# A new order in front of the first attention head, and a table of chunk rows, in a clustered attention and two-MoE kernel

## The chip, the cores and the metric

The kernel runs on one NeuronCore of one Trainium2 chip. The metric is device time in microseconds, the median of several executions; lower is better. All times below are microseconds unless marked ns.

## What is computed

The reference has three parts, each fed by the one before:

```python
# 1. clustered attention: B=2, H=8, S=768, D=64, 16 clusters per head
q_assign, k_assign = argmax(q_n @ c_n.T), argmax(k_n @ c_n.T)        # normalised rows
scores = where(q_assign == k_assign, scale * q @ k.T, -1e9)
attn = softmax(scores);  x = attn @ v                                # -> 1536 tokens x 512
# 2. top-1 mixture of experts: 8 experts, 512 -> 1024 -> 512
expert_idx = argmax(xn @ en.T / tau);  gate = softmax(...)[expert_idx]
out[mask] = gate * (relu(x[mask] @ w1[e]) @ w2[e])
# 3. one dense layer with a rational activation: 512 -> 2048 -> 512
h = x @ w_in;  g = P(h) / (1 + |b0||h| + |b1|h*h + 1e-6);  y = g @ w_out
```

## The kernel before

It is one program in which every engine has its own hand-written stream, held together by semaphores. Matrix products of float32 precision are made of float32r parts: each operand is cut into a high part (`w_high`, `XH`, `HH`, `PTH`) and a low part (`w_low`, `XL`, `HL`, `PTL`), and products of high with high, high with low and low with high are added up.

**Attention.** 16 heads (batch times head), each of 6 query tiles of 128 rows. `steps` on each engine does two heads with 6 steps each. In step i of head h, TensorE transposes the probabilities of tile i (line 423, six transposes of `PR`, which wait for `exp_done`), forms the scores of tile i+2 (`scores`, lines 382 and 383; from i = 4 on those are tiles 0 and 1 of head h+1), and does one part of the preparation of the next head (`prep_part`: parts 0 and 1 transpose q and k, line 356; parts 2 and 3 multiply with the cluster centers, line 364, 12 products of 32 columns in all; part 4 transposes the one-hot rows, line 369) and of the products with v (`values`, lines 397 and 398). ScalarE turns scores into `PR` (line 683), copies the transposed tile to `PTH` (line 710), q and k to `T` (line 670) and the one-hot rows to `OHT` (line 675). VectorE subtracts for `PTL` (line 1120), takes the row maximum `NM` (`rowmax`, line 1033) and runs `one_hots`, five small instructions (lines 1043 to 1051, for m = 0 to 4). GpSimd makes the operands of the scores out of `T` (`operands`, lines 904 to 921), the parts of v (`v_parts`, lines 931 and 933) and, once `OHT` is there, the mask rows of the operands (`mask_rows`, lines 939 and 942); the scores of tile 0 of head g wait for mask row B and the first 128 columns of mask row A of that head.

**The prologue.** Before `steps(0)` TensorE does head 0's preparation by hand. `idle(n)` issues n products of a zero tile (`junk`, 128 x 512 bf16, line 458) into a PSUM bank; nothing reads the result. VectorE scales the centers (line 1020), makes `ident_b` and `EB` (lines 1022 and 1024), then the two subtractions that complete head 0's operands (lines 1027 and 1029), then `one_hots(0, 0..4)`, then a chain of small instructions for the expert embeddings (`inverse_norms`, `rtau`, `edup`, up to line 1164), then `rowmax(0,0,0)` and `rowmax(0,0,1)`. The first score product waits for both subtractions (`first_dve`), two ScalarE copies (`first_act`) and the mask rows.

**Router and experts.** VectorE counts tokens per expert and writes `table` (first chunk, end chunk and first row of each expert). GpSimd scatters the rows, sorted by expert, to `xs_dram` with 12 indirect DMAs (`rows_sent`). Tokens are processed in chunks of 256 (`CH`); every expert has at least one. SyncE's queue loads each chunk (`load_chunk`, line 297) into the one buffer `xs`, after the chunk before it has been scaled (`xs_scaled`), and the weights of expert e+2 after expert e is through (`used_up`, `load_expert`, lines 244 and 251). On VectorE `low_piece` (line 1104) cuts the low part of one of eight pieces of an expert's weights, `cut_chunk` (line 1269) that of a chunk, and line 1277 makes `HL`.

## Time and profile before

| | us |
|---|---|
| median of 3 runs (790.11, 792.35, 792.65) | 792.35 |
| the profiled execution | 793.0 |
| its span | 791.2 |
| TensorE matmul busy | 751.8 (95%) |
| VectorE busy | 619.0 (78%) |
| ScalarE busy | 463.2 (59%) |
| GpSimd busy | 368.7 (47%) |
| DMA queue of SyncE and ScalarE | 24.2% of 16 engines' span |

The span is counted from the first instruction. Attention takes it up to about 290 us, the router up to 314, the experts up to 512 and the last layer the rest. A row of the timeline gives start, duration, engine, line, operation, what is written and read, the shape and the count, and in brackets the idle time before it and what ended it. A row of the chain gives start, time on the chain, and the work. A row of the windows gives the stretch, its length, the busy time (and count) of TensorE's matmuls, its weight loads, VectorE, ScalarE and GpSimd, the granted TensorE clock, the DMA share and GB/s.

### The profile page before, as it was taken

What the parts mean: (1) busy time and instruction counts of PE and PEld (TensorE: products, weight loads), DVE (VectorE), ACT (ScalarE), POOL (GpSimd) and SP (SyncE); (2) the same over time, 40 slices, a digit from 0 to 9 for tenths busy, and PEclk for the clock granted to TensorE, in tenths of its full rate; (3) what the DMA queues carried; (4) which work ended last, traced back from release to release, by engine and by line L of the source; (5) the groups of instructions that cost most, each with busy time, mean ns of one, the idle gap of its engine ahead of it and who ended that gap; (6) DMA issues with size and microseconds to landing.
All of it is one profiled execution on the core that took longest, in us unless ns stands there. A gap on an engine that the chain in (4) does not pass through costs nothing.

```text
span 791.2 us, 15464 instructions
## 1 busy us (share of the span) xinstructions
PE 751.8 (95%) x5361; PEld 701.3 (89%) x5363; DVE 619.0 (78%) x1010; ACT 463.2 (59%) x889; POOL 368.7 (47%) x337
## 2 busy tenths in 40 slices
PE   7899999999999974999999999799999999999997
PEld 4899999999889963999999999789999999999995
DVE  4688888888988877865677666999987878787774
ACT  4677888778778862222122221267876767667673
POOL 3567766776556406844435532832231313222232
PEclk9799999999999996999999999999999999999999
DMA  9321111111121048476445765700000000000000
GB/s 266 80 51 31 31 40 42 38 30 40 30 93 57 1 156 291 128 244 210 165 166 185 242 215 185 255 13 1 1 28 1 27 1 1 27 0 27 0 27 27
DMA packets 70150, 68.29 MB, mean 86 GB/s; under 512 B 31704, under 2 KB 55128, under 8 KB 70112
## 3 DMA queue, kind: packets, MB, share of 16 engines
q1 hardware_dynamic: 67104, 60.31, 24.2%
q0 software_dynamic: 2080, 7.29, 2.5%
q8 instruction: 19, 0.31, 0.2%
q10 hardware_dynamic: 928, 0.23, 0.1%
q14 instruction: 19, 0.16, 0.1%
HBM read 56.99 MB, written 10.83 MB: 86 GB/s over the span
## 4 chain that ended last, share of the span: by engine, by line
PE 54%; issue 23%; DVE 9%; POOL 8%; ACT 2%; DMA 2%; POOLq 0%; SPq 0%; DVEq 0%; ACTq 0%
PE PS L423 8%; PE PS L540 7%; PE PS L542 7%; PE PS L541 7%; POOL HL L981 6%; PE PS L397 4%; PE PS L382 4%; PE PS L398 4%; PE PS L383 4%; PE PS L364 2%; PE PS L406 2%; DVE w_low L1104 2%; DMA w_raw<-in_moe_w_in 1%; POOL out L990 1%; PE PS L458 1%
## 5 line engine op out<-in xcount | busy, mean ns | idle before, releaser
L540 PE MATMUL PS<-XH,w_high 128*128 128x256 f32 x640 | 182.1, 284 | 6.1 <-DVE XL L1322 4.1
L542 PE MATMUL PS<-XH,w_low 128*128 128x256 f32 x640 | 181.9, 284 | 0.0
L541 PE MATMUL PS<-XL,w_high 128*128 128x256 f32 x640 | 181.7, 284 | 0.0
L901 POOL TENSOR_SCALAR w_high<-w_raw 128x1024 fp32r<-128x1024 f32 x80 | 113.7, 1444 | 94.0 <-DMA w_raw<-in_moe_w 76.4
L981 POOL TENSOR_TENSOR HL<-U,HH 128x512 fp32r<-128x512 f32 x48 | 62.6, 1304 | 188.6 <-ACT HH L836 188.6
L540 PEld LDWEIGHTS PS<-XH,w_high 128*128 128x128 f32 x640 | 123.4, 193 | 9.1 <-DVE XL L1322 4.3
L541 PEld LDWEIGHTS PS<-XL,w_high 128*128 128x128 f32 x640 | 123.4, 193 | 1.7
L1120 DVE TENSOR_TENSOR PTL<-PS,PTH 128x384 fp32r<-128x384 f32 x192 | 98.2, 552 | 33.1 <-ACT PTH L710 32.4
L542 PEld LDWEIGHTS PS<-XH,w_low 128*128 128x128 f32 x640 | 123.3, 193 | 0.0
L1104 DVE TENSOR_TENSOR w_low<-w_raw,w_high 128x1024 fp32r<-128x1024 f32 x80 | 120.6, 1547 | 1.3 <-POOL w_high L901 1.2
L710 ACT ACTIVATE PTH<-PS 128x384 fp32r<-128x384 f32 x192 | 84.1, 490 | 44.1 <-PE PS L423 42.7
L1033 DVE TENSOR_REDUCE NM<-PS 128x1 f32<-128x768 f32 x96 | 91.0, 949 | 3.4 <-PE PS L383 3.4
L683 ACT ACTIVATE PR<-PS,NM 128x768 f32<-128x768 f32 x96 | 87.2, 908 | 3.4 <-DVE NM L1033 3.4
L423 PE MATMUL PS<-consts,PR 128*128 128x128 f32 x576 | 83.1, 282 | 4.3 <-ACT PR L683 4.3
L540 PE MATMUL PS<-w_high,HH 128*128 128x512 f32 x192 | 75.5, 393 | 1.8 <-POOL HL L981 1.8
L423 PEld LDWEIGHTS PS<-consts,PR 128*128 128x128 f32 x576 | 68.3, 147 | 9.7 <-ACT PR L683 3.8
L541 PE MATMUL PS<-w_low,HH 128*128 128x512 f32 x192 | 75.2, 392 | 0.0
L382 PE MATMUL PS<-B,A 128*128 128x512 f32 x192 | 74.1, 386 | 0.7 <-POOL A L942 0.7
L542 PE MATMUL PS<-w_high,HL 128*128 128x512 f32 x192 | 74.7, 389 | 0.0
L540 PE MATMUL PS<-HH,w_high 128*128 128x256 f32 x256 | 73.1, 286 | 0.0
L542 PE MATMUL PS<-HH,w_low 128*128 128x256 f32 x256 | 72.4, 283 | 0.0
L541 PE MATMUL PS<-HL,w_high 128*128 128x256 f32 x256 | 72.4, 283 | 0.0
(199 smaller groups left out, 1667.4 us busy)
## 6 DMA issues: line engine op xcount, KB each, us to landing
w_raw<-in_moe_w SPq DMA_DIRECT2D x64, 512.0 KB, 6.6
xs<-xs_dram SPq DMA_DIRECT2D x8, 578.0 KB, 3.8
w_raw<-in_moe_w_in SPq DMA_DIRECT2D x8, 512.0 KB, 8.6
w_raw<-in_moe_w_out SPq DMA_DIRECT2D x8, 512.0 KB, 6.9
QK<-in_q SPq DMA_DIRECT2D x16, 192.0 KB, 3.2
V<-in_v SPq DMA_DIRECT2D x16, 192.0 KB, 2.4
QK<-in_k SPq DMA_DIRECT2D x15, 192.0 KB, 3.3
x_dram<-XO SPq DMA_DIRECT2D x1, 1728.0 KB, 7.5
```

Of the source, the lines that this page charges most:

```text
L382: nc.tensor.matmul(o[:, lo:hi], A1[par][:, cols], B1[par][:, lo:hi], start=True, stop=False)
L423: last = nc.tensor.transpose(pt_bank[hf][:, j * P:(j + 1) * P], PR[i % 2][:, c:c + P], ident)
L540: nc.tensor.matmul(o, wh, xh, start=first, stop=False)
L541: nc.tensor.matmul(o, wh, xl, start=False, stop=False)
L542: return nc.tensor.matmul(o, wl, xh, start=False, stop=last)
L683: nc.scalar.activation(PR[i % 2][:, :], s_bank(i % 2), ACT.Exp, bias=NM[:, par, i:i + 1], accum_out=SM[:, par, i, 0:1]).then_inc(exp_done, 1)
L710: nc.scalar.activation(PTH[grp][:, 3 * hf:3 * hf + 3, at:at + P], pt_bank[hf].rearrange("p (a q) -> p a q", a=3), ACT.Copy).then_inc(pth_d ...
L901: return nc.gpsimd.tensor_scalar(HIGH[par][:, p, :], RAW[par][:, p, :], 1.0, 0.0, ALU.mult, ALU.add)
L981: nc.gpsimd.tensor_tensor(HL[:, g:g + 2, :].rearrange("p a t -> p (a t)"), U[j % 2][:, :], HH[:, g:g + 2, :].rearrange("p a t -> p (a t)") ...
L1033: nc.vector.tensor_reduce(NM[:, par, i:i + 1], s_bank(i % 2), AX.X, ALU.max, negate=True).then_inc(max_done, 1)
L1104: nc.vector.tensor_tensor(LOW[par][:, p, :], RAW[par][:, p, :], HIGH[par][:, p, :].bitcast(F32), ALU.subtract).then_inc(w_low, 1)
L1120: nc.vector.tensor_tensor(PTL[i // GT][:, 3 * hf:3 * hf + 3, at:at + P], pt_bank[hf].rearrange("p (a q) -> p a q", a=3), PTH[i // GT][:, 3 ...
```

## The change

Two parts, and nothing in the computation of any value that is read later.

**In front of and in head 0.** On TensorE the first `idle(5)` becomes `idle(10)`; an `idle(2)` is put ahead of the transposition of the centers, and the `idle(5)` behind it becomes `idle(2)`; an `idle(3)` is put ahead of the first scores; `prep_part(1, 1, 2)` ahead of `steps(0)` is replaced by `idle(2)` and moved into step 0 of head 0, behind the transposes and the scores; in head 0 part 4 for head 1 moves from step 2 to step 3, on ScalarE too. On VectorE the two subtractions of head 0 move behind `one_hots(0, ..)`, and in head 0 the five `one_hots` of head 1 go behind the row maxima of steps 0, 1 and 2, instead of ahead of those of steps 0 and 1.

**Chunks of the experts.** VectorE computes, with seven small instructions on one partition after `cut_chunk(0)`, a table `row_at` with the first row of each chunk, and signals `rows_known`. SyncE reads a chunk's row from it after the wait for `xs_scaled`, requests chunk 1 ahead of the token numbers (`tok_sorted`), and, for each expert, requests its second chunk (or the next expert's first), then the next weights, and only then the chunks that follow.

```diff
             sp.wait_ge(table_done, 1)
+            sp.wait_ge(zero_rows, 16)
+            sp.wait_ge(rows_sent, 16 * NT)
...
-            def first_chunk(e):
-                lo, off = bounds(sp, e, (0, 2))
-                sp.wait_ge(xs_scaled, 2 * lo)
-                load_chunk(off)
-            def more_chunks(e):
-                lo, hi, off = bounds(sp, e)
+            def load_next(i):
+                sp.wait_ge(xs_scaled, 2 * i)
+                load_chunk(start_of(sp, i))
+            def second_chunk(lo):
+                load_next(lo + 1)
+            def more_chunks(lo, hi):
                 with sp.If(lo + 1 < hi):
-                    with sp.Fori(lo + 1, hi) as i:
-                        sp.wait_ge(xs_scaled, 2 * i)
-                        load_chunk(column(off, lo, i))
+                    with sp.Fori(lo + 2, hi + 1) as i:
+                        load_next(i)
...
+            sp.wait_ge(rows_known, 1)
+            lo, hi = bounds(sp, 0, (0, 1))
+            second_chunk(lo)
                 sp.dma_start(tok_sorted[...], ...)
-            more_chunks(0)
-            first_chunk(1)
+            more_chunks(lo, hi)
             with sp.Fori(0, E // 2 - 1) as ep:
                 for n in range(2):
-                    more_chunks(2 * ep + n + 1)
-                    first_chunk(2 * ep + n + 2)
+                    lo, hi = bounds(sp, 2 * ep + n + 1, (0, 1))
+                    second_chunk(lo)
                     used_up(2 * ep + n)
                     load_expert(2 * ep + n + 2, n)
+                    more_chunks(lo, hi)
...
 # TensorE, steps
                         if i == 0:
+                            if not before:
+                                prep_part(h + 1, 1 - par, 2)
                             if not far:
                                 prep_part(h + 1, 1 - par, 3)
...
                         elif i == 2:
-                            if not far:
+                            if before and not far:
                                 prep_part(h + 1, 1 - par, 4)
...
                         elif i == 3:
+                            if not before:
+                                prep_part(h + 1, 1 - par, 4)
...
 # TensorE, prologue
-            idle(5)
+            idle(10)
             pe.wait_ge(consts_in, 16)
             prep_part(0, 0, 0)
             prep_part(0, 0, 1, pt_bank[1])
+            idle(2)
             pe.wait_ge(pro_dve, 7)
             nc.tensor.transpose(cbank, cbuf[...], ident).then_inc(pro_pe, 1)
-            idle(5)
+            idle(2)
...
             prep_part(1, 1, 0)
+            idle(3)
             pe.wait_ge(first_act, 2)
...
-            prep_part(1, 1, 2)
+            idle(2, PS[:, 5, :])
             steps(0, start=True)
...
 # ScalarE, steps
-                        if i == 2 and not far:
+                        if i == (3 if start and par == 0 else 2) and not far:
                             prep_part(h + 1, 1 - par, 4)
...
 # VectorE, steps
-                        if i < 2 and not far:
+                        if i < 2 and before and not far:
                             for m in ((0, 1, 2), (3, 4))[i]:
                                 one_hots(h + 1, m)
                         if i < 4:
                             rowmax(h, par, i + 2)
...
+                        if i < 3 and not before:
+                            for m in ((0, 1), (2, 3), (4,))[i]:
+                                one_hots(h + 1, m)
...
 # VectorE, behind cut_chunk(0)
+            def chunk_starts():
+                n = 2 * E - 2
...
+                follows(nc.vector.tensor_tensor_scan(number, ones, ones, 0.0, ALU.mult, ALU.add))
+                follows(nc.vector.tensor_tensor(s3, number.unsqueeze(2).to_broadcast([1, n, E]), each(ends), ALU.subtract))
+                follows(nc.vector.scalar_tensor_tensor(l3, s3, float(CH), each(first), ALU.mult, ALU.add))
+                follows(nc.vector.tensor_scalar(s3, s3, 1.0, 2.0 ** 20, ALU.is_lt, ALU.mult))
+                follows(nc.vector.tensor_tensor(l3, l3, s3, ALU.add))
+                follows(nc.vector.tensor_reduce(least, l3, AX.X, ALU.min))
+                nc.vector.tensor_scalar(row_at[:, 0:n], least, float(-CH), float(TOK), ALU.add, ALU.min).then_inc(rows_known, 1)
             cut_chunk(0)
+            chunk_starts()
             for p in range(4, 8):
                 low_piece(0, 0, p)
```

The small rows `count, first, chunks, ends` move from a buffer of their own (`tf`) into `t12`.

## Rows read from the trace of the kernel before

**Rows 1.** Busy time by windows, one of the attention stage.
```profile
64.00:80.00 16.00, 16.00 (x121) 15.28 (x120) 13.86 (x29) 12.89 (x29) 11.45 (x12) 1.00 0.16 38
```
**Rows 2.** Timeline of TensorE, its first two rows.
```profile
1.49 2.31 PE L458 MATMUL PS<-junk 128*128 128x512 bf16 x5 [1.49 <-POOL junk L893]
5.49 1.54 PE L356 MATMUL PS<-consts,QK 128*128 128x128 f32 x6 [1.68 <-DMA consts<-in_consts]
```
**Rows 3.** The chain of work that ended last, from 8 to 50 us.
```profile
8.27 2.13 PE PS L458 x5
10.40 2.40 PE PS L364 x12
12.80 3.41 PE PS L458 x8
16.21 0.66 PE PS L369 x6
...
19.19 0.47 PE PS L382
...
23.54 0.69 PE PS L423 x6
...
33.22 0.67 PE PS L369 x6
...
37.73 0.23 PE PS L382
...
41.81 0.64 PE PS L364 x6
```
**Rows 4.** Timeline of VectorE, from 7 to 29 us.
```profile
7.78 1.38 DVE L1024 COPY EB<-consts 64x512 f32<-64x512 f32 x2
...
12.91 0.36 DVE L1043 TENSOR_REDUCE AMX<-PS 128x12 f32<-128x192 f32 x1 [1.27 <-PE PS L364]
...
14.48 0.36 DVE L1051 TENSOR_TENSOR OH<-AEQ,AM 128x192 bf16<-128x192 f32 x1
...
16.10 0.87 DVE L1164 TENSOR_SCALAR edup<-ebuf,rtau 8x512 f32<-8x512 f32 x2
20.18 1.82 DVE L1033 TENSOR_REDUCE NM<-PS 128x1 f32<-128x768 f32 x2 [3.21 <-PE PS L383]
...
27.20 1.25 DVE L1047 TENSOR_TENSOR AEQ<-AEQ,consts 128x192 f32<-128x192 f32 x1
```
**Rows 5.** Timeline of GpSimd, from 22 to 37 us.
```profile
22.79 0.82 POOL L904 TENSOR_SCALAR A<-T 64x768 fp32r<-64x768 f32 x1 [3.06 <-ACT T L670]
...
26.41 1.82 POOL L919 TENSOR_TENSOR A<-T,A 64x768 fp32r<-64x768 f32 x1
...
32.35 1.00 POOL L933 TENSOR_TENSOR VS<-V,VS 128x384 fp32r<-128x384 f32 x1
...
35.79 0.98 POOL L942 TENSOR_SCALAR A<-OHT 16x128 fp32r<-16x128 f32 x2
```
**Rows 6.** Timeline of ScalarE, the first softmax row.
```profile
21.18 0.90 ACT L683 ACTIVATE PR<-PS,NM 128x768 f32<-128x768 f32 x1 [0.78 <-DVE NM L1033]
```
**Rows 7.** Windows of 1 us, where the granted clock changes.
```profile
24.00:25.00 1.00, 1.00 (x7) 0.85 (x5) 0.53 (x2) 1.00 (x3) 0.92 (x2) 0.71 0.00 0
...
34.00:35.00 1.00, 1.00 (x7) 1.00 (x6) 0.21 (x1) 1.00 (x2) 0.12 (x1) 0.67 0.80 184
```
**Rows 8.** DMA issues of the page: the chunks of the experts.
```profile
xs<-xs_dram SPq DMA_DIRECT2D x8, 578.0 KB, 3.8
```
**Rows 9.** Timeline of VectorE in the first chunk, from 320 to 327 us.
```profile
320.54 0.69 DVE L1277 SCALAR_TENSOR_TENSOR HL<-PS,HH 128x512 fp32r<-128x512 f32 x1 [1.08 <-ACT HH L809]
...
326.30 0.69 DVE L1277 SCALAR_TENSOR_TENSOR HL<-PS,HH 128x512 fp32r<-128x512 f32 x1 [0.26 <-ACT HH L809]
```
**Rows 10.** Timeline of TensorE: the first product that needs a low part HL.
```profile
325.47 0.28 PE L540 MATMUL PS<-HH,w_high 128*128 128x256 f32 x1
```
**Rows 11.** Timeline of SyncE's queue around the first chunk.
```profile
324.57 5.68 SPq L297 DMA_DIRECT2D xs<-xs_dram  x2
```

More of the change, by code:

```diff
@@ L186, in program @@
         parts_ready, gate_pe, gate_in = sem("parts_ready"), sem("gate_pe"), sem("gate_in")
-        r_act, r_dve, r_pe, scaled, table_done = (sem(n) for n in ("r_act", "r_dve", "r_pe", "scaled", "table_done"))
+        r_act, r_dve, r_pe, scaled, table_done, rows_known = (sem(n) for n in ("r_act", "r_dve", "r_pe", "scaled", "table_done", "rows_known"))
         rows_sent, xs_in, tok_in = sem("rows_sent"), sem("xs_in"), sem("tok_in")
@@ L216, in bounds, with start_of @@
                                    skip_runtime_bounds_check_because=WHY) for r in rows]
+        def start_of(eng, i):
+            return nc.values_load(row_at[:, bass.ds(i, 1)], engines=[eng.engine], min_val=0, max_val=TOK, skip_runtime_bounds_check_because=WHY)
         def column(off, lo, i):
@@ L315, in used_up @@
                 sp.wait_ge(y_ps, 2 * end)
+            sp.wait_ge(rows_known, 1)
+            lo, hi = bounds(sp, 0, (0, 1))
+            second_chunk(lo)
             with nc.allow_non_contiguous_dma(reason="a token's number stands at the end of its row"):
                 sp.dma_start(tok_sorted[:, :].unsqueeze(2), xs_dram[0:TOK, TCOL:XW].bitcast(I32).rearrange("(t p) w -> p t w", p=P)).then_inc(tok_in, 16)
-            more_chunks(0)
-            first_chunk(1)
+            more_chunks(lo, hi)
             with sp.Fori(0, E // 2 - 1) as ep:
                 for n in range(2):
-                    more_chunks(2 * ep + n + 1)
-                    first_chunk(2 * ep + n + 2)
+                    lo, hi = bounds(sp, 2 * ep + n + 1, (0, 1))
+                    second_chunk(lo)
                     used_up(2 * ep + n)
                     load_expert(2 * ep + n + 2, n)
-            more_chunks(E - 1)
-            total, = bounds(sp, E - 1, (1,))
-            sp.wait_ge(xs_scaled, 2 * total)
-            load_chunk(TOK)
+                    more_chunks(lo, hi)
+            lo, total = bounds(sp, E - 1, (0, 1))
+            second_chunk(lo)
             used_up(E - 2)
             load_columns(0, w_in, range(8))
+            more_chunks(lo, total)
             sp.wait_ge(h_ps, 4 * total)
@@ L453, in steps, with idle @@
                                 prep_part(h + 2, par, 2)
-            def idle(n):
+            def idle(n, bank=obank):
                 for _ in range(n):
-                    nc.tensor.matmul(obank, junk[:, 0:P], junk[:, :], start=True, stop=True)
+                    nc.tensor.matmul(bank, junk[:, 0:P], junk[:, :], start=True, stop=True)
             pe.wait_ge(pool_ready, 3)
-            idle(5)
+            idle(10)
             pe.wait_ge(consts_in, 16)
@@ L1242, in _ @@
             nc.vector.tensor_copy(GP[:, :, 2], rest[:, 1, :]).then_inc(parts_ready, 1)
-            count, first, chunks, ends = (tf[:, n, :] for n in range(4))
+            count, first, chunks, ends = (t12[0:1, n, 0:E] for n in range(4))
             follows(nc.vector.tensor_copy(first, EXC[0:1, :, 0]))
@@ L1290, in chunk @@
                                       PS[:, 6, :].rearrange("p (a t) -> p a t", a=2)).then_inc(y_dve, 1)
+            def chunk_starts():
+                n = 2 * E - 2
+                steps_, low_ = consts[0:1, P:P + n * E], consts[0:1, 281 + NT:281 + NT + n * E]
+                s3, l3 = (v.rearrange("p (i e) -> p i e", e=E) for v in (steps_, low_))
+                each = lambda v: v.unsqueeze(1).to_broadcast([1, n, E])
+                number = LG[0:1, :, :].rearrange("p t e -> p (t e)")[:, 0:n]
+                least = LG[0:1, :, :].rearrange("p t e -> p (t e)")[:, 2 * E:2 * E + n]
+                ones = one96[0:1, :, :].rearrange("p e t -> p (e t)")[:, 0:n]
+                follows(nc.vector.tensor_tensor_scan(number, ones, ones, 0.0, ALU.mult, ALU.add))
[5 more added lines that the diff above has]
+                nc.vector.tensor_scalar(row_at[:, 0:n], least, float(-CH), float(TOK), ALU.add, ALU.min).then_inc(rows_known, 1)
             dve.drain().then_inc(y_dve, 1)
             cut_chunk(0)
+            chunk_starts()
             for p in range(4, 8):
```

13 lines of the change are left out of this document (6 added, 7 removed).

## Prediction

> **What bounds the kernel now.** I read the windows of 16 us first, to see where TensorE has gaps. In the attention stage a window has TensorE busy for all of its 16.00 us, at a granted clock of 1.00 [rows 1]; the windows between 48 and 208 us look like this one. So once the first head is through, TensorE sets the pace, and time won or lost in front of it arrives at the end whole, as long as nothing there waits for a transfer. The expert stage and the last layer are dense on TensorE too. The first 37 us aren't: the timeline and the chain of waits there run over five engines, and this is where the first part of the change acts.
>
> Follow the chain in that stretch. TensorE starts five zero products at 1.49, then waits 1.68 for the constants and transposes q and k from 5.49 [rows 2]. Five more zero products lie on the chain for 2.13, the center products for 2.40, eight zero products for 3.41, and only then come the one-hot transposes at 16.21 and the first scores at 19.19 [rows 3]. A 512-column product takes 2.13 / 5 = 0.43 there, which is the 1.2 GHz level, although the clock's column says 1.00 in the windows before 24 us; durations are what I trust. The granted clock falls in the window from 24 us and is back in the one from 34 us [rows 7]; by the shares 0.71 and 0.67 that is from 24.4 to 34.7, or 10.3 us at half rate.
>
> **Part by part: up to the first scores.** The first idle grows by five products: 1.49 + 10 x 0.43 = 5.8 against constants there at 5.49 [rows 2], so the transposes of q and k start 0.3 later. The new pair ahead of the centers' transposition costs at most 0.85, but VectorE's `EB` copies, for which the center products wait, end only at 7.78 + 1.38 = 9.16 [rows 4]; they hide both. The pair behind (0.85, instead of 2.13) ends at about that time too. The center products start at 9.2 instead of 10.40: 1.2 won whatever the clock does.
>
> What comes next depends on the clock. TensorE is now without a gap from 1.49 to 9, where it had the gap of 1.68 and a shorter one. I take it that the clock reaches 2.4 GHz by 9 us. Then 12 center products take 2 x 0.64 = 1.3, by the six at 41.81, instead of 2.40 [rows 3], and end at 10.5. `one_hots(0)` took from 12.91 to 14.48 + 0.36 = 14.84, that is 1.93 [rows 4]; it now starts at 10.6, since the two subtractions no longer stand in front, and ends at 12.5. The eight zero products take 1.7 and end at 12.2, so nothing waits for them. The one-hot transposes start at 12.6 instead of 16.21: 3.6 won. From them to the first scores it was 19.19 - 16.21 = 2.98 over ScalarE and GpSimd; less the 0.3 that six transposes save at the full rate it is 2.7, so the scores start at 15.3. The `idle(3)` ahead of them (0.65) fills a gap. The two subtractions go over 768 columns each, as a row maximum does (1.82 / 2 = 0.91 [rows 4]); they now stand from 12.5 to 14.4, beside that path, and cost it nothing.
>
> **To the first transposes.** VectorE must then do the embedding chain, which took from 14.84 to 16.10 + 0.87 = 16.97, or 2.1 [rows 4]. It now starts behind the subtractions, at 14.5, and ends at 16.6 to 16.7; the first maximum, which was 0.99 behind the scores (20.18 - 19.19), would be ready to start at 16.3. So VectorE is late by 0.4 and the maximum starts at 16.7 instead of 20.18: 3.4 won, and the exponential at 17.8 instead of 21.18 [rows 6]. `steps(0)` began at 23.54 [rows 3] because `prep_part(1,1,2)` stood in front of it; the exponential alone would have allowed 22.2. Now 18.8: 4.7 won.
>
> **Head 0.** Two things must meet before the scores of head 1, which were at 37.73 [rows 3].
> GpSimd: operands and v parts ran from 22.79 to 32.35 + 1.00 = 33.35 without a stop [rows 5], 10.6. They start with `T` of head 1, which follows the exponential, at 19.4; they end at 29.9, and the two mask rows add 1.4 (0.87 + 0.5, the first half of the 0.98 at 35.79). Bound: 31.3, or 6.4 won.
> The one-hots: they now end after step 2 and their transposes stand in step 3. A step takes 2.4 to 2.8 when no clock is lost, so step 3 starts at 26.5 to 27, the transposes stand at 28.5, and 2.7 later the mask is there: 31.2. But VectorE has an instruction in `one_hots` that waited: `AEQ<-AEQ,consts` took 1.25 against 0.36 of its neighbours while GpSimd ran line 919 from 26.41 for 1.82 [rows 4, 5]. It will now be issued near 24.7 (behind the maximum of step 1), when GpSimd stands in lines 919 and 921 again. It can lose from 0 to about 1.9, and I take 1.1, what a row maximum and an exponential behind it would pass on. So the scores of head 1 start near 32.5, which is 5.2 won; the bound with nothing lost is 6.4.
>
> The Trainium skill, "SBUF — State Buffer" under "Who interferes with whom", says that a VectorE instruction with two SBUF inputs is blocked by a GpSimd instruction that reads SBUF, for as long as that one runs. By that rule the loss could be a whole 1.8, and the gain 4.5 instead of 5.2; the 1.25 in the row agrees with the rule.
>
> **The chunk table.** Only one chunk per expert exists here: `xs` is loaded 8 times, for chunks 1 to 7 and the empty one behind [rows 8]. So every `more_chunks` is empty and the new order of the weights changes nothing; the requests keep their places behind `xs_scaled` and `used_up`. One register read now stands behind the wait, in front of a chunk that is needed most of a chunk's time later: 0. Chunk 1 was issued at 324.57 [rows 11] and is now ahead of the token numbers: some earlier, off the path. Its new wait `rows_known` is met by about 317.
> VectorE gets seven instructions of at most 112 elements on one partition. I price each at 0.2 to 0.36 (0.36 is one of 192 elements on 128 partitions [rows 4]): 1.4 to 2.5, in front of four low pieces, which all move by that. VectorE's first `HL` pieces have 1.08 and 0.26 idle in front of them [rows 9]; so the last one, at 326.30 + 0.69 = 327.0, is late by at most 2.5 - 1.3 = 1.2. TensorE needs the first at 325.47 [rows 10], and the last after 18 products of 0.12, at 327.6. It is late by 0 to 0.6; I take 0.
>
> **The sum.** 5.2 on the profiled execution of 793.0 gives 787.8. That execution was 0.65 above the median of 792.35, so I put 787.2 for the median. All of it is in the first 33 us.
>
> **Rivals.**
> *The clock falls again in head 0.* It did at 24.4 after a stretch with gaps and small products, and between 15 and 22 the new order has such a stretch too: two gaps of 0.5 to 0.9 and the embeddings' transposes. Then step 0 costs 1.2 + 1.3 + 2.3 = 4.8 and steps 1 and 2 some 2.9 each, step 3 starts at 29.4, the one-hot transposes at 31.9, the scores at 35.1: 2.7 won, or 789.7. The extra zero products speak against it.
> *The clock rises no sooner.* Half of TensorE's work from 5.8 to 9 is transposes. Then the center products run from 9.2 to 11.6, eight zero products to 15.0, and the one-hot transposes are 1.2 early, but `idle(4)`, part 0 of head 1 and `idle(3)` take 3.5 at the low rate and hold the scores at 19.2. What stays is the wait of 1.3 ahead of `steps(0)` and some of head 0: 1.3 to 2.5, or about 790.6. In the trace the rise between 31 and 34.7 came over a mix of scores and transposes, which speaks against.
> The Trainium skill, "TensorE: Matmul & The Clock Gate", Part 4, says that transposes do not engage the full clock as other products do. By that rule it would be this rival; the rows around 34 us lean the other way.
> *Slower: the moved one-hot transposes come last.* If the clock is low both up to the scores and through head 0, step 0 starts at 22.2, step 3 at 32.8, the transposes at 35.3 and the scores at 38.4, 0.7 after the 37.73 of before, and the 3.4 of work behind them, which was at the full clock, adds 1.7: 2.4 slower, 794.7. It decides from where the transposes start later than 34.7; they were at 33.22 [rows 3].
> *It doesn't arrive.* The gain of some 5 is given back at a later low-clock stretch that moves or lengthens, or the median falls within the 2.5 between before's own runs: about 791.8.
>
> **How the numbers follow.** Chances: the forecast (785.8 to 788.6) 0.50, the clock falls again (788.6 to 790.8) 0.21, rises no sooner (789.8 to 791.2) 0.10, doesn't arrive (791 to 793) 0.13, slower 0.06. The range leaves out the slower case, half of the case before it, and the lower end beyond the GpSimd bound of 6.4 with 0.6 for the runs: 785.3 to 792.0. A difference of 0.3% is 2.4 us, about what a measurement here can tell from no change. Faster by more, below 790.0, takes the forecast, two thirds of the second case and a little of the third: 0.66. Within: 0.30. Slower by more: 0.04.
>
> **What would show it.** The granted clock at the full level from 9 us on, center products in 1.3, the first scores near 15.3, `steps(0)` near 18.8, the scores of head 1 near 32.5, and from there each row of before 5.2 earlier, to the end. If the scores of head 1 are later than 34.5, look at the clock between 18 and 32; if they are early and the end isn't, look at the windows where the clock is below 1.00 after 200 us. If more than 0.6 of idle stands before TensorE's product of `HH` in chunk 0, the seven instructions weren't free.

## The result and the profile after

| | before | after |
|---|---|---|
| median of 8 runs each, same chip | 791.27 (789.65 to 793.49) | 787.96 (786.28 to 789.11) |
| profiled execution | 793.0 | 787.2 |
| its span | 791.2 | 785.4 |
| mean granted TensorE clock | 0.977 | 0.986 |

The ratio of after to before is 0.9952, interval 0.9937 to 0.9967: 3.3 us (by the medians) faster where 5.2 was forecast. The profiled executions are 5.8 apart. These two numbers are the puzzle of this case. The table that I had priced at 0 costs some 2 us. The profiled pair doesn't show it, because the execution of before that I read was late in two places, in front of head 1 and again in the router.

The timeline of TensorE in the kernel after, from the first zero product to the first transposes of head 0 (start, duration, engine, line, operation, what is written and read, count, and in brackets the idle time before it and what ended it):

```profile
1.50 4.11 PE L467 MATMUL PS<-junk 128*128 128x512 bf16 x10 [1.50 <-POOL junk L904]
5.47 0.87 PE L361 MATMUL PS<-consts,QK 128*128 128x128 f32 x6
6.18 0.59 PE L467 MATMUL PS<-junk 128*128 128x512 bf16 x2
8.35 0.33 PE L475 MATMUL PS<-consts,cbuf 128*128 128x128 f32 x1 [1.57 <-DVE cbuf L1031]
8.52 0.59 PE L467 MATMUL PS<-junk 128*128 128x512 bf16 x2
9.78 1.52 PE L369 MATMUL PS<-CBD,T 128*128 128x32 f32 x12 [0.67 <-DVE EB L1035]
11.14 1.89 PE L467 MATMUL PS<-junk 128*128 128x512 bf16 x8
13.40 0.51 PE L374 MATMUL PS<-ident_b,OH 128*128 128x128 bf16 x6 [0.36 <-DVE OH L1057]
...
16.52 0.47 PE L387 MATMUL PS<-B,A 128*128 128x512 f32 x1 [0.46 <-POOL A L953]
...
19.92 0.87 PE L428 MATMUL PS<-consts,PR 128*128 128x128 f32 x6 [0.30 <-ACT PR L694]
...
30.51 0.52 PE L361 MATMUL PS<-consts,QK 128*128 128x128 f32 x3 [1.23 <-ACT OHT L686]
```

The same view of the kernel before has:

```profile
10.19 2.61 PE L364 MATMUL PS<-CBD,T 128*128 128x32 f32 x12
12.62 3.60 PE L458 MATMUL PS<-junk 128*128 128x512 bf16 x8
```

So the center products take 1.52 instead of 2.61, the eight zero products 1.89 instead of 3.60, and the one-hot transposes stand at 13.40 instead of 16.01 (the chain of [rows 3] counts the same rows a little differently: 2.40, 3.41 and 16.21). The chain of work that ended last has the rest of it (start, time on the chain, work):

```profile
17.97 0.88 DVE NM L1039
18.87 1.00 ACT PR L694 x2
```

So the exponential of head 0 begins at 18.87 (21.18 in [rows 6]) and `steps(0)` at 19.92 (23.54). The scores of head 1 start at 32.51 by the timeline and 32.73 by the chain (37.73 before), its first transposes at 37.29 by the timeline (42.28 in before). The windows of 6 us over head 0 show why its steps are also shorter. Columns: the stretch, its length, busy time of TensorE, its weight loads, VectorE, ScalarE, GpSimd, granted clock, DMA share, GB/s. After:

```profile
24.00:30.00 6.00, 3.66 (x28) 2.91 (x26) 5.97 (x12) 4.73 (x12) 5.67 (x6) 1.00 0.00 0
```

and before:

```profile
22.00:28.00 6.00, 5.31 (x30) 5.07 (x31) 2.68 (x7) 3.13 (x9) 4.89 (x5) 0.70 0.10 17
28.00:34.00 6.00, 4.59 (x22) 3.92 (x21) 5.61 (x10) 3.17 (x8) 5.02 (x6) 0.50 0.12 34
```

After, TensorE is at the full level there and has only 3.66 of 6 us to do: VectorE (5.97) and GpSimd (5.67) set this stretch. The low level of [rows 7] is gone.

Later, the last row of attention's output is ready at 284.41 against 290.09: 5.7 ahead; between head 1 and there, before had another stretch at the lower level (3.4 us from 226, where the windows have a granted clock of 0.60) and after had none. At the end, 5.8. Read like this, nothing was lost between attention and the end. But two things hide behind it. First, this execution of before lost time in the router that no other trace of this case lost. TensorE and VectorE in before, and TensorE in after, up to the first product of an expert (`XH`, the first hidden product):

```profile
308.52 2.98 PE L458 MATMUL PS<-junk 128*128 128x512 bf16 x7 [4.74 <-issue]
...
313.86 0.38 PE L540 MATMUL PS<-XH,w_high 128*128 128x256 f32 x1 [0.41 <-issue]
```

```profile
306.34 0.17 DVE L1252 TENSOR_REDUCE xs<-PS 128x2 f32<-128x6 f32 x1 [1.94 <-remote]
```

```profile
307.16 0.38 PE L551 MATMUL PS<-XH,w_high 128*128 128x256 f32 x1 [0.41 <-DVE XL L1283]
```

TensorE stood idle for 4.74 in front of the router's zero products, against 2.3 in each of the 13 other traces, and VectorE's 1.94 is in no other trace either; what held it isn't shown. So the first hidden product is 6.7 ahead, not 5.7. Second, the first chunk gives this back: `XL` of the next chunk starts at 332.94 and 327.34, 5.6 ahead. The router and the first chunk look different after. GpSimd and VectorE there:

```profile
308.79 0.97 POOL L983 DMA_INDIRECT xs_dram<-XO,pos_i  x1 [0.30 <-issue]
310.06 4.68 POOL L983 DMA_INDIRECT xs_dram<-XO,pos_i  x1 [0.30 <-issue]
315.04 0.97 POOL L983 DMA_INDIRECT xs_dram<-XO,pos_i  x1 [0.30 <-issue]
316.08 12.98 POOL L912 TENSOR_SCALAR w_high<-w_raw 128x1024 fp32r<-128x1024 f32 x8
```

```profile
307.54 0.19 DVE L1316 TENSOR_TENSOR_SCAN LG<-one 1x14 f32<-1x14 f32 x1
...
309.19 0.16 DVE L1322 TENSOR_SCALAR EQ<-LG 1x14 int32<-1x14 f32 x1
309.27 4.61 DVE L1110 TENSOR_TENSOR w_low<-w_raw,w_high 128x1024 fp32r<-128x1024 f32 x4
...
317.17 2.06 DVE L1110 TENSOR_TENSOR w_low<-w_raw,w_high 128x1024 fp32r<-128x1024 f32 x1 [2.08 <-POOL w_high L912]
...
321.13 0.68 DVE L1291 SCALAR_TENSOR_TENSOR HL<-PS,HH 128x512 fp32r<-128x512 f32 x1
```

The seven instructions of the table stand from 307.54 to 309.35. Beside the four low pieces behind them one scatter, 0.97 alone, takes 4.68. The high parts of the next expert's weights, which are queued behind the scatters on GpSimd, start at 316.08; VectorE, in order, waits 2.08 for the first of them with the last two `HL` pieces behind it; and TensorE waits for `HL`:

```profile
321.94 0.38 PE L551 MATMUL PS<-HH,w_high 128*128 128x256 f32 x1 [0.85 <-DVE HL L1291]
```

In before no product of this chunk waits for `HL`; its `HH` products begin at 325.47 [rows 10].

### The profile page after: what moved, and what is told of

It is laid out like the page before. It is cut to its first block, busy times and chain, and to the rows that moved or that the text cites. A ratio compares the mean times of both kernels' runs of the same rounds, so it can differ in the third digit from the quotient of the medians.

```text
span 785.4 us, 15466 instructions
## 1 busy us (share of the span) xinstructions
PE 746.6 (95%) x5371; PEld 695.0 (88%) x5372; DVE 618.3 (79%) x1017; ACT 463.2 (59%) x889; POOL 370.8 (47%) x337
## 4 chain that ended last, share of the span: by engine, by line
PE 53%; issue 24%; DVE 10%; POOL 9%; ACT 3%; DMA 1%; POOLq 0%; DVEq 0%; ACTq 0%
PE PS L428 8%; PE PS L551 8%; PE PS L552 7%; PE PS L553 7%; POOL HL L992 6%; PE PS L402 4%; PE PS L403 4%; PE PS L387 4%; PE PS L388 4%; PE PS L369 2%; PE PS L411 2%; POOL xs_dram L983 2%; POOL out L1001 1%; PE PS L361 1%; DVE w_low L1110 1%
## 5 line engine op out<-in xcount | busy, mean ns | idle before, releaser
L428 PE MATMUL PS<-consts,PR 128*128 128x128 f32 x576 | 80.7, 276 | 5.2 <-ACT PR L694 5.0
L428 PEld LDWEIGHTS PS<-consts,PR 128*128 128x128 f32 x576 | 65.9, 143 | 11.4 <-ACT PR L694 4.9
```

Of the source, the lines that this page charges most:

```text
L428: last = nc.tensor.transpose(pt_bank[hf][:, j * P:(j + 1) * P], PR[i % 2][:, c:c + P], ident)
```

## Theories and how they are told apart

Four readings of "3.3 instead of 5.2 by the medians, 5.8 in the profiles" stand against each other. One: the prologue is worth what was forecast, the table is free, and the medians differ only because before's executions differ among themselves. Two: the prologue is worth it, and the table takes a part back around the first chunk. Three: much of the prologue's gain is the clock, so the products of zeros carry it, not the order of the instructions. Four: where two readings name a wait (the `HL` pieces, the scatter, the moved one-hots), the wait is the cost and taking it away gives the time back.

In all experiments the kernels' register reads of the expert table are written a little differently, so that a wrong value can't lead a loop or a transfer out of range; they are therefore to be compared with each other first, and with the kernel before on the same chip second. In all of them "the table" is one edit: the seven instructions of VectorE together with SyncE's new order. No kernel has one without the other. In the first group each value read is checked against its range; in the second and third, the values of two of the rows are masked (`v & 15`):

```diff
-                                   skip_runtime_bounds_check_because=WHY) for r in rows]
+            return [nc.s_assert_within(v & 15, bottom[r], top[r], ...) if r < 2 else v
+                    for r, v in zip(rows, got)]
```

| kernel | median | range, runs | ratio to before on that chip |
|---|---|---|---|
| first group: before | 791.64 | 28 runs | 1 |
| checked before | 796.76 | 794.13 to 797.97, 6 | 1.0055 (1.0034 to 1.0076) |
| checked after | 791.42 | 790.23 to 794.51, 12 | 0.9995 (0.9981 to 1.0008) |
| checked, prologue only | 789.94 | 788.53 to 793.03, 11 | 0.9973 (0.9957 to 0.9988) |
| checked, table only | 794.48 | 792.02 to 797.25, 12 | 1.0038 (1.0023 to 1.0054) |
| second group: before | 791.54 | 28 runs | 1 |
| masked before | 790.38 | 787.68 to 793.20, 12 | 0.9991 (0.9974 to 1.0008) |
| masked after | 788.51 | 787.49 to 789.32, 11 | 0.9951 (0.9936 to 0.9967) |
| masked, prologue only | 786.07 | 783.14 to 788.01, 6 | 0.9930 (0.9906 to 0.9954) |
| masked after, old zeros | 790.56 | 789.15 to 791.72, 12 | 0.9976 (0.9962 to 0.9990) |
| third group (another chip): before | 790.09 | 35 runs | 1 |
| table early | 789.35 | 787.72 to 791.56, 12 | 0.9994 (0.9979 to 1.0009) |
| `HL` first | 792.43 | 790.46 to 794.04, 12 | 1.0021 (1.0005 to 1.0037) |
| one-hots in the old place | 791.14 | 788.05 to 792.71, 12 | 1.0011 (0.9996 to 1.0026) |
| three mends together | 792.58 | 791.20 to 794.94, 12 | 1.0030 (1.0017 to 1.0043) |

## Both halves, with checked reads

**Checked before and checked after.** The edit is the dropped argument `skip_runtime_bounds_check_because` in `bounds`; nothing else.

> The kernel before, with one addition that all kernels of this study carry: a register check behind each value read from the table of the experts. It is the baseline for them and gives a second trace of before. The checks stand on queues that wait anyway: 0 to 0.8 us slower than before. Theory A (the first part wins 5 us at head 1 and keeps it) expects the scores of head 1 near 37.7 again. Theory B (low-clock stretches fall elsewhere in each execution, and that is what moves the medians) expects the low stretch near 225 us of the first trace to be absent or elsewhere here, worth 1 to 2 us.

> The changed kernel with the same register checks. Theory A: 4.5 to 5.5 us faster than g_before, the scores of head 1 near 32.7 as in the first trace of after. Theory B: 3 to 4 us faster in the median, with the scores of head 1 at 32.7 but some of it given back by low-clock stretches later.

The checks cost the kernel before 5.1 (796.76 against 791.64). The waits of TensorE in its profile (us in total, times, longest) have it:

```profile
PE PS L540 <- issue: 5.1, 3, 1.7
PE PS L536 <- ACT xg L792: 1.3, 1, 1.3
```

The checks stand in front of an expert's products, up to 1.7 each (before has 2.0 in four such waits, none above 0.5), and in front of the load of chunk 1, for which TensorE then waits 1.3. Between the checked kernels the change is worth 5.3, more than between the plain ones. The checked kernel after has fewer reads in front of that load and not the wait of 1.3, which is a part of the difference. So these two say that the change helps, but not how much of the plain 3.3 is which part. In the checked kernel before, head 1's first transposes come at 39.22, not at 42.28: the first sign that its prologue has more than one timing.

**Prologue only.** All of SyncE's section as before, and no table:

```diff
-            chunk_starts()
-            sp.wait_ge(rows_known, 1)
-            lo, hi = bounds(sp, 0, (0, 1))
-            second_chunk(lo)
...
+            more_chunks(0)
+            first_chunk(1)
```

> The changed kernel without the table of chunk rows: SyncE's order and VectorE's work in the expert stage are those of before. If the seven small instructions and what follows from them cost TensorE the 0.9 us seen in front of its first HH product, this is 0.5 to 1.2 us faster than g_after, and TensorE has no idle there. If that idle is chance, it equals g_after within 0.3.

**Table only.** The prologue and the steps of before, with the table and the new order on SyncE (the reverse of the diff above on the kernel before).

> The kernel before with the table of chunk rows and SyncE's new order alone. My forecast priced it at 0; the trace of after says up to 0.9 us slower than g_before. If the order of requests were worth something it would be faster than g_before by over 0.5.

The prologue alone is 1.5 faster than both parts together (789.94 against 791.42). TensorE still waits 0.8 for chunk 1 in the prologue-only kernel and not in the checked kernel after, so 1.5 is too small a price for the table if anything. The table alone is 2.3 faster than the checked kernel before. It saves checked reads in front of chunk 1 (the wait of 1.3 is gone), so this pair is no measure of the table; what makes up the rest of the 2.3 isn't shown. Its profile is of use: the long scatter is there, with the old prologue, and so is the wait for `HL`.

```profile
312.01 4.66 POOL L977 DMA_INDIRECT xs_dram<-XO,pos_i  x1 [0.30 <-issue]
```

```profile
PE PS L545 <- DVE HL L1282: 0.8, 1, 0.8
```

So the lengthened scatter comes with the table and not with the prologue.

## Both halves again, with light reads

The masked form takes the checks out of the comparison.

> The kernel before, where the values read from the table of the experts pass one bitwise operation instead of the register check, which had put three waits of 1.7 us on TensorE. Expected: within 0.5 us of the unaltered kernel before, about 791.9. Theory C (the clock of before rises early in some executions and late in others) expects the scores of head 1 at 34.7 in one kind and at 37.7 in the other, with the twelve center products in 1.5 or in 2.4 us; theory A expects 37.7 always.

> The changed kernel with the same bitwise operation. Expected: about 788.2, and 3 to 4 us below m_before. Theory C: the center products take 1.5 us and the scores of head 1 stand between 31.4 and 32.8, so the gain is 3 us over the early kind of before and 5 to 6 us over the late kind. Theory A: 5 us below m_before.

> The changed kernel without the table of chunk rows. If VectorE's seven small instructions cost TensorE the 0.8 to 1.0 us that stood in front of an HH product in three traces with the table, 0.6 to 1.2 us below m_after (787.2) and no such idle; if the table is free, equal to m_after within 0.4.

The masked kernels before and after are 790.38 and 788.51, and the prologue alone is 786.07. By medians the new prologue is worth 4.3, and the table costs 2.4 of them. The cost agrees with the 1.5 of the checked pair in sign; I take 1.5 to 2.4. With 6 runs of the prologue alone, from 783.14 to 788.01, neither number is sharp, and the 5.2 of the forecast isn't excluded for the prologue: against the plain kernel before on this chip it is 5.5 (0.9930, interval 0.9906 to 0.9954). Its GpSimd and VectorE around the first chunk:

```profile
309.43 1.97 POOL L985 DMA_INDIRECT xs_dram<-XO,pos_i  x1 [0.31 <-issue]
...
312.74 12.99 POOL L914 TENSOR_SCALAR w_high<-w_raw 128x1024 fp32r<-128x1024 f32 x8
```

```profile
305.92 4.63 DVE L1112 TENSOR_TENSOR w_low<-w_raw,w_high 128x1024 fp32r<-128x1024 f32 x4
...
313.83 2.06 DVE L1112 TENSOR_TENSOR w_low<-w_raw,w_high 128x1024 fp32r<-128x1024 f32 x1 [0.93 <-POOL w_high L914]
```

The same four low pieces run beside the scatters, and two of these take 1.96 and 1.97, none more. The masked kernel after has:

```profile
308.60 5.44 POOL L985 DMA_INDIRECT xs_dram<-XO,pos_i  x1 [0.30 <-issue]
...
316.65 12.97 POOL L914 TENSOR_SCALAR w_high<-w_raw 128x1024 fp32r<-128x1024 f32 x8
```

```profile
PE PS L553 <- DVE HL L1293: 1.9, 2, 1.0
```

In the nine traces of kernels with the table the longest scatter is 4.6 to 5.5; in the five without it, 1.97. The low pieces that stand beside it are done 4.6 after they began, and in all nine the scatter ends 5.45 to 5.47 after they began: it is held for as long as the pieces run, and its duration says only how early it started. From there the route of the cost is in the traces: counted from the first hidden product, the next expert's high parts start at 10.2 instead of 7.2 (316.65 - 306.42 and 312.74 - 305.54), VectorE waits for them in front of `HL`, and TensorE waits 1.9 for `HL`. Where VectorE's order in the expert stage is that of after or before, the size follows too: with a scatter of 4.66 to 4.68 (after, table only, old zeros) TensorE waits 0.8 to 0.9 for `HL`, with one of 5.16 to 5.47 (checked after, masked after, one-hots in the old place) 1.8 to 1.9, and in the five without the table not at all. From the first hidden product to `XL` of the next chunk it takes 19.08, 19.08 and 19.50 in the plain and masked kernels without the table, 20.14 to 21.47 in those with it (22.15 and 21.67 where `HL` comes first, an experiment below).

The masked kernel before also shows another timing of its prologue. TensorE:

```profile
6.03 1.54 PE L358 MATMUL PS<-consts,QK 128*128 128x128 f32 x6 [2.22 <-DMA consts<-in_consts]
...
7.58 2.05 PE L460 MATMUL PS<-junk 128*128 128x512 bf16 x5
9.46 1.42 PE L366 MATMUL PS<-CBD,T 128*128 128x32 f32 x12
...
16.50 0.47 PE L384 MATMUL PS<-B,A 128*128 128x512 f32 x1 [0.93 <-POOL A L944]
...
37.92 0.85 PE L425 MATMUL PS<-consts,PR 128*128 128x128 f32 x6
```

Here the old order has its center products in 1.42, the first scores at 16.50, level with after, and head 1 at 37.92 instead of 42.28. By the durations the clock rose around 9 us in this execution and not before 16 in the one that I had read, where the eight zero products from 12.62 still took 3.60.

The new prologue isn't safe from this either. In the masked kernel after, with ten zero products in front, the windows from 11 to 14 us have a granted clock of 0.50 while TensorE is busy without a gap:

```profile
10.66 3.56 PE L469 MATMUL PS<-junk 128*128 128x512 bf16 x8
```

The one-hot transposes come at 14.06 there, and `steps(0)` at 19.93; in four traces whose center products started at nearly the same time (9.07 to 9.22) they come at 12.7 to 12.8, and `steps(0)` at 19.2 to 19.35.

## What in the prologue carries the gain

**Old zeros.** The order of after with the number and places of the zero products of before.

```diff
-            idle(10)
+            idle(5)
...
-            idle(2)
...
-            idle(2)
+            idle(5)
...
-            idle(3)
-            idle(2, PS[:, 5, :])
```

> The changed kernel with the zero products of before (5 in front, none ahead of the centers, 5 behind, none ahead of the scores and of the first step) and everything else changed. Theory C: the zeros only make the early clock certain, so this is as fast as m_after in executions where the clock rises early and about 2 us slower where it does not: median 0.5 to 1.5 us above m_after. If the zeros are the whole gain it is at m_before; if the new order is the whole gain it equals m_after within 0.4.

It is 2.05 slower than the masked kernel after (790.56 against 788.51). In its profile the center products are at the lower level again:

```profile
10.07 2.61 PE L371 MATMUL PS<-CBD,T 128*128 128x32 f32 x12
12.49 3.22 PE L469 MATMUL PS<-junk 128*128 128x512 bf16 x8
...
18.38 0.47 PE L389 MATMUL PS<-B,A 128*128 128x512 f32 x1 [0.83 <-POOL A L952]
```

Head 1's first transposes come at 39.18, against 37.29, which agrees. So 2.05 of the prologue's 4.3 is the zeros. The rest, about 2.2, goes to the order, if the table costs the same 2.4 here; by itself the kernel is level with the masked kernel before (790.56 and 790.38).

**One-hots in the old place.** `one_hots` of head 1 in VectorE's steps 0 and 1, part 4 in step 2 of TensorE and ScalarE.

```diff
-                        if i < 2 and before and not far:
+                        if i < 2 and not far:
...
-                        if i < 3 and not before:
-                            for m in ((0, 1), (2, 3), (4,))[i]:
-                                one_hots(h + 1, m)
...
-                            if not before:
-                                prep_part(h + 1, 1 - par, 4)
```

> The changed kernel with the one-hots of head 1 where they were (VectorE ahead of the row maxima of steps 0 and 1, their transposes in step 2). My forecast priced the new place at some 1 us within head 0, less a wait of the products behind. The traces of after show a wait of 1.2 us for OHT in step 3 that the new place brings, and GpSimd free for the mask rows only at 31.1. So 0 to 1 us slower than m_after; if the new place had been worth the 2.9 us between step 1 and step 3 of the first trace of before, it would be over 2 us slower.

From `steps(0)` to head 1's first transposes it takes 37.54 - 19.30 = 18.24, against 37.29 - 19.93 = 17.36 in the masked kernel after. TensorE waits more for the exponential, and the totals of that wait are 6.9 and 4.7:

```profile
25.58 0.88 PE L430 MATMUL PS<-consts,PR 128*128 128x128 f32 x6 [2.05 <-ACT PR L694]
```

The new place is worth 0.9 in the traces. The two kernels ran on different chips, so their medians are not subtracted. Their ratios to before, 1.0011 and 0.9951, lie 0.6% or 4.7 us apart, far more than the traces explain. Masked after wasn't run on the third chip, so it stays open whether ratios carry from one chip to the other or whether the new place is worth more than 0.9. Within the third group kernels can be compared; against after they can't be, to better than these 4.7.

## Trying to take the table's cost away

**Table early.** `chunk_starts()` ahead of `cut_chunk(0)` on VectorE, so that the seven instructions end in front of the low pieces that meet the scatters.

```diff
-            chunk_starts()
+            chunk_starts()
             cut_chunk(0)
```

> The changed kernel with the seven instructions of the chunk table ahead of cut_chunk(0), where VectorE sat idle for 0.8 to 1.4 us, instead of behind it. They take 1.7 us. Theory D (the table costs because VectorE's four low pieces behind it come at a moment at which they hold one of GpSimd's scatter instructions for 4.7 to 5.5 us, so that w_high of the next expert starts late and VectorE waits for it in front of HL): if the low pieces come at the same time as without the table, the long scatter instruction is gone, TensorE waits for no HL, and the kernel is 1 to 2 us below m_after. Rival E (the instructions cost by their own length alone): little changes, since up to 0.9 us of them still stands in front: 0 to 0.5 us below m_after, and the long scatter instruction remains.

The wait for `HL` falls from 1.9 to 0.4. But the long scatter stays, and the seven instructions, from 304.52 to 306.31, now stand in front of `XL` of the first chunk, for which TensorE waits:

```profile
308.25 4.64 POOL L985 DMA_INDIRECT xs_dram<-XO,pos_i  x1 [0.30 <-issue]
```

```profile
PE PS L553 <- DVE XL L1285: 1.5, 1, 1.5
```

I had explained the scatter by the moment at which the low pieces start behind the table. They start directly behind `XL` here, as without the table, and the scatter is as long. That explanation fell. Nor is it the point of the pieces at which the scatter starts: it starts 0.02 after them in the checked prologue-only kernel and takes 0.97, and 0.03 after them in the masked kernel after and takes 5.44. The ratio, 0.9994, shows no gain on after's 0.9951, but that is a comparison across chips.

**`HL` first.** In the loop over the four pieces of hidden units the low piece no longer stands in front of the last two `HL`:

```diff
-                    if e is not None and fp >= 2:
-                        low_piece(e + 1, 1 - par, fp - 2)
-                    for p in range(2, 5):
+                    for p in range(0, 5):
```

> The changed kernel with the first two low pieces of the next expert behind all four HL pieces of a chunk, instead of between them. Theory D: the scatter instruction is as long as before (4.7 to 5.5 us) and w_high as late, but no HL stands behind a wait for w_high any more, so TensorE's wait of 0.8 to 1.9 us for HL is gone: 0.8 to 1.9 us below m_after. If other chunks need those low pieces early, TensorE waits for w_low or XL in later chunks, and it is equal or slower.

TensorE no longer waits for `HL` on VectorE, and the kernel is slower than before (1.0021) and 3.1 slower than table early on the same chip. The edit acts on every expert. At the last one, five low pieces then stand in front of `XL` of the last layer:

```profile
491.07 9.35 DVE L1112 TENSOR_TENSOR w_low<-w_raw,w_high 128x1024 fp32r<-128x1024 f32 x5
```

```profile
PE PS L553 <- DVE XL L1354: 7.5, 1, 7.5
PE PS L553 <- DVE w_low L1112: 2.2, 3, 0.7
```

The masked kernel after waits 3.8 there. The wait was removed and a larger one made.

**Three together.** Table early, `HL` first, and GpSimd's first operands held (`pool.wait_ge(pro_dve, 7)`) until the centers are scaled.

> The changed kernel with three mends: the table ahead of cut_chunk(0), the two low pieces behind HL, and GpSimd's first two operands behind VectorE's scaling of the centers, with which they collide in the first trace of after (0.99 against 0.42 us). Theory D: 1.5 to 3 us below m_after, at or below m_prologue_only (786.1), no long scatter instruction, no wait for HL, the centers scaled in 0.42 us. If the mends don't add up, it equals the better of the two kernels with one mend.

The centers' scaling takes 0.42, but it takes that in all kernels but after, most of them without this hold, so nothing shows that the last mend did it. The long scatter is there with 4.63 and the wait for `XL` is 7.6. The time is that of `HL` first (792.58 and 792.43), and 3.2 above table early, about the size of the longer wait for `XL` (7.6 against 4.1). Mends don't add up when one of them makes a larger wait.

## Why the prediction was right, and where it was not

**Center products, forecast 9.2, came at 9.78.** The zeros were hidden as worked out: the constants' transposes start at 5.47. The clock was at the full level sooner than "by 9": six transposes in 0.87, and two zero products in 0.59. TensorE was not without a gap, as I had assumed: 1.57 of idle stands in front of the centers' transposition, since the work ahead of it was done by 6.8 and the scaling of the centers was not. But then `T` is ready sooner, and GpSimd's `A` (7.36, line 915) meets the scaling of the centers:

```profile
7.30 0.99 DVE L1031 TENSOR_SCALAR cbuf<-cbuf,small 128x64 f32<-128x64 f32 x2
```

In the nine other kernels with the new order that pair takes 0.41 or 0.42, so 0.57 is what this collision cost, in this execution; in the eight of them with the new zeros the center products start between 8.38 and 9.29, around the forecast. I had not looked for one; it is what an earlier engine triggers. The Trainium skill, "SBUF — State Buffer" under "Who interferes with whom", says that whichever engine is first holds the shared port pair while the other is blocked, and lists such an instruction among those that can take it. The 0.99 beside 0.42 agrees with that.

**One-hot transposes, forecast 12.6, came at 13.40, scores 16.52 for 15.3, maximum 17.90 for 16.7, exponential 18.87 for 17.8, `steps(0)` 19.92 for 18.8.** All carry the 0.6 of the centers. `one_hots(0)` took 1.92, as forecast, but started 0.2 further behind the center products, and from the transposes to the scores it took 3.1, not 2.7. VectorE's embedding chain ended at 17.97, 0.5 behind the point from which the first maximum could start (16.52 + 0.99), as forecast (0.4). The step of the prologue that was wrong by most is the collision; the won time here was 3.6 of 4.7.

**Scores of head 1, forecast 32.5, came at 32.51 to 32.73.** The time and the 5.0 won (37.73 - 32.73) are as forecast, with a better middle than I had assumed: `AEQ` was blocked for 0.67 instead of 1.25, where I had put a loss of 1.1. GpSimd's last v part ended at 31.08, forecast 29.9 by a start at 19.4 that became 20.49, and the mask rows stood at 31.16 and 32.07. What I had not named is a wait in step 3: part 0 of head 2's operands is queued behind the moved one-hot transposes and waits 1.23 for ScalarE's copy `OHT` (30.51). It is inside the time that GpSimd needs anyway, so here it cost nothing at the end.

**What arrives.** "From there each row 5.2 earlier, to the end" held roughly in the profiles: 5.0 at head 1, 5.7 at the output of attention, 6.7 at the first hidden product, 5.6 at the next chunk, 5.8 at the end. That the end is near 5.2 is luck: the lead grew by 0.7 up to the router, where before had its second stretch at the lower level, and by 1.0 at before's long stop in the router, neither of them in the forecast, and the first chunk with the table took 1.1 back.

**The table, priced at 0 with 0.6 as the upper end: wrong.** This is the term that was mis-sized. The seven instructions take 1.8, inside my 1.4 to 2.5. The last `HL` was to be late by at most 1.2 and TensorE by at most 0.6; TensorE waits 0.85 in the profile after and 1.9 in the masked one, and the medians give 1.5 to 2.4. I had counted VectorE's own instructions and the idle time in front of `HL`, and not what runs beside them: GpSimd's scatters, with the next expert's high parts queued behind them and VectorE waiting in order for these. The prediction said that more than 0.6 of idle in front of the `HH` product would show it, and it did. The upper end of 0.6 was too low by 0.9 to 1.8.

**The baseline was an execution of the late kind.** The sum was right against its own execution, 5.2 for 5.8. But its starting point, a clock low until after 16 us and again from 24.4 to 34.7, is one of several timings of the old prologue. Head 1's first transposes came at 42.28 in that trace, 39.2 in two others with the old prologue, and 37.92 in a third; in the nine traces with the new prologue and its zeros they lie between 35.9 and 37.5, the middle one at 36.6. So the new prologue is worth 1.3 to 5.7 per execution (an estimate, from 36.6), by medians 4.3, and setting the sum against one execution, 0.65 above the median in total, did not show it.

**How near the time was, and why.** The gain was 3.3 and not 5.2. The table's 1.5 to 2.4 is the size of that difference; a prologue worth 4.3 in place of 5.2 may be a part of it, but isn't shown. In the masked kernels the two give 1.9 (4.3 - 2.4), less than the 3.3 of the plain ones, and that difference is within the noise of the runs. The time came out at 787.96, 0.8 from the forecast 787.2, because a second error had the opposite sign: my baseline, 792.35 from three runs, was 1.1 above the 791.27 of eight. That is luck.

**The rivals.** *The clock falls again in head 0*: it did not, the granted clock is 1.00 from 0 to 36 us in after; it fell before head 0 in the masked kernel after. *The clock rises no sooner*: it rose sooner; the new order with the old zeros shows how near this rival was, with center products of 2.61 in its profile. Its 790.56 is not a test of the rival's 790.6, as the table's cost is in it. The rule of the Trainium skill, "TensorE: Matmul & The Clock Gate", Part 4, that transposes don't engage the full clock would have made this the case. After, the six transposes of q and k run at the full level (0.87 for six, against 1.54 in the masked kernel before), with ten zero products in front of them. So the trace shows transposes at the full level; whether transposes alone would bring it about, no run here shows. *Slower*: the one-hot transposes ended at 29.3, well ahead of 34.7. *It doesn't arrive*: about 2 of it is given back, at the first chunk. A later low-clock stretch plays a part in single executions: one between 220 and 229 us is in four of the 14 traces, three of them with the new order (old zeros, checked prologue only, the three mends), so it belongs neither to the old prologue nor to the new one.

## What to carry to other kernels

Before a gain is read from one execution, see whether its clock rose where it rises in others: stretches at the lower level made this prologue look 3 to 4 us worse (42.28) than it was in its three other traces (39.2, 39.2, 37.92). Nor does the rest of such a pair cancel by itself: follow the lead from stage to stage, and not only at the end. Instructions added to one engine "in idle time" are priced by what waits in order behind them and by what the other engine runs beside them, not by their own length. A wait in the list is not its price: moving work out of its way lifted 1.9 and cost 3.7 at another stage.

## What the runs showed of the hardware

**One prologue, several clock timings.** With the old prologue, center products took 2.61 in one execution (before) and 1.42 in another (masked before), as the engine was at 1.2 GHz or had reached 2.4 by then. The runs of the kernel before lay between 786.8 and 794.3, over all groups; in the second group the 12 runs with a mean granted clock of at most 0.975 had a median of 793.8, the 8 with at least 0.979 one of 790.3. The zeros, worth nothing to the result, bought 2 us of the median (790.56 and 788.51). They don't hold the clock in every execution (0.50 from 11 to 14 us in the masked kernel after), and it isn't shown that they narrow the spread. The masked kernel after spans 1.8 us and the one with the old zeros 2.6, but the prologue-only kernels with the new zeros span 4.5 and 4.9.

**A scatter of 0.97 that takes 4.6 to 5.5.** It is beside VectorE's four pieces with two inputs, which last 4.6 in a row, and it appears with the table in nine traces of nine and without it in none of five. The same traces have four such pieces 8 to 9 us earlier, beside scatters that take 1.0 and 1.96 or 1.97. What in the table brings it about is open: neither the moment of the pieces nor the old or new prologue changes it, and a kernel with seven other instructions in the table's place, or with SyncE's new order alone, was not tried. SyncE requests the chunks only after its wait for all scatters (`rows_sent`), which speaks against its order as the cause. The Trainium skill, "SBUF — State Buffer" under "Who interferes with whom", has a VectorE instruction with two inputs contend with a GpSimd instruction that reads, for as long as one runs; that allows for 1.2 by the length of one piece (an estimate), which the scatters of 1.96 agree with, and the long ones have 3.7 to 4.5 over the 0.97, three to four times that.

**Reads into registers.** With a range check behind each read TensorE waited up to 1.7 in front of an expert, where it had waited up to 0.5, and the kernel became 5.1 slower (796.76 against 791.64).
